# Head and tail of a token mixing with two MLPs on one core: work for tile 1 moved from VectorE to GpSimd, and the last down-projection reordered

## The diff under test

- Tile 0: its own rows of `x` get a semaphore of their own, and VectorE starts with the last tap, which needs only them; GpSimd's two taps are now taps 4 and 5.
- ScalarE loads sigmoid's table behind the second exponential, ahead of the weight splits; the first split of `wo1` moves behind the copies into `xS`; the splits of weights 4 to 7 move one step forward.
- Tile 1: GpSimd forms the softmax sums (seven small operations) ahead of its splits, then the normalised weights, and the last two taps and their sum behind its split 4. VectorE keeps five taps and one addition for GpSimd's part, no longer reduces the rows nor copies the weights. Tile 1 is turned after step 8, as all the others.
- The low parts of the hidden steps 0 and 1 of tile 0 come one step later in VectorE's order.
- The last down-projection does the outputs of the banks 2 and 3 (the last 64) first. They are summed and turned first; the other 128 are copied, summed and turned in two halves, into free banks.

```diff
--- before
+++ after
@@ -43,15 +43,13 @@
-def turning_step(t):
-    return 9 if isinstance(t, int) and t == 0 else 8
+TURNING_STEP = 8
...
-    q = turning_step(t) + 1 if f is None else f + (f > turning_step(t) and not (isinstance(t, int) and t == TILES - 1))
+    q = TURNING_STEP + 1 if f is None else f + (f > TURNING_STEP and not (isinstance(t, int) and t == TILES - 1))
     return ((F1 + 1) * u + q) % 2
...
@@ -115,6 +113,8 @@
+        shared_next = [outs[:, n * TJ * D:(n + 1) * TJ * D].rearrange("p (j d) -> p j d", j=TJ) for n in range(2)]
         ident = sb("ident", [P, P], F32)
...
@@ -223,7 +231,8 @@
                 own = HALO - TJ * t
-                sp.dma_start(xs[:, t, own:, :], x_v[:, 0:TJ * (t + 1), :]).then_inc(x_in[t], 16)
+                sp.dma_start(xs[:, t, own:, :], x_v[:, 0:TJ * (t + 1), :]) \
+                    .then_inc(x_in[t] if t else own_in, 16)
                 for a in (0, SEQ_PARTS):
...
@@ -357,19 +366,42 @@
                                     ALU.subtract).then_inc(shifted, 1)
-            pool.wait_ge(x_in[0], 48)
+            def two_taps(t, dst, taps):
+                pool.wait_ge(x_in[t], 32 + t * 16)
+                for n, k in enumerate(taps):
+                    nc.gpsimd.tensor_tensor(heads(dst[n]), heads(xs[:, t, k:k + TJ, :]), tap_weights(k),
+                                            ALU.mult).then_inc(shared_taps, 1)
+                pool.wait_ge(shared_taps, 3 * t + 2)
+                nc.gpsimd.tensor_tensor(dst[0], dst[0], dst[1], ALU.add).then_inc(shared_taps, 1)
...
             pool.wait_ge(prob_copied, 1)
-            for n, k in enumerate((TAPS - 2, TAPS - 1)):
-                nc.gpsimd.tensor_tensor(heads(shared[n]), heads(xs[:, 0, k:k + TJ, :]), tap_weights(k),
-                                        ALU.mult).then_inc(shared_taps, 1)
-            pool.wait_ge(shared_taps, 2)
-            nc.gpsimd.tensor_tensor(shared[0], shared[0], shared[1], ALU.add).then_inc(shared_taps, 1)
-            for c in range(F1 // CH):
-                for f in range(c * CH, (c + 1) * CH):
-                    split_w1_lo(f)
-                split_wo1_lo(c)
+            pool.wait_ge(own_in, 16)
+            two_taps(0, shared, (TAPS - 3, TAPS - 2))
+            next_rows = tapw[:, HT:2 * HT, :]
+            pool.wait_ge(exp_done, 2)
+            nc.gpsimd.tensor_tensor(tsum[:, :], next_rows[:, :, 0], next_rows[:, :, 1], ALU.add).then_inc(next_sum, 1)
+            for k in range(2, TAPS):
+                pool.wait_ge(next_sum, k - 1)
+                nc.gpsimd.tensor_tensor(tsum[:, :], tsum[:, :], next_rows[:, :, k], ALU.add).then_inc(next_sum, 1)
+            pool.wait_ge(next_sum, TAPS - 1)
+            nc.gpsimd.tensor_scalar_add(tsum[:, :], tsum[:, :], 1e-9).then_inc(next_sum, 1)
+            for f in range(CH):
+                split_w1_lo(f)
+            split_wo1_lo(0)
+            split_w1_lo(CH)
+            pool.wait_ge(att, ATT_OPS + 4)
+            nc.gpsimd.tensor_tensor(prob[:, :, :], next_rows, tsum[:, :].unsqueeze(2).to_broadcast([P, HT, TAPS]),
+                                    ALU.mult).then_inc(next_prob, 1)
+            pool.wait_ge(next_prob, 1)
+            two_taps(1, shared_next, (TAPS - 2, TAPS - 1))
+            for f in range(CH + 1, F1):
+                split_w1_lo(f)
+                if f % CH == CH - 1:
+                    split_wo1_lo(f // CH)
             for r in range(TWOS):
...
@@ -550,8 +582,26 @@
                 last_hi_of(j, TWOS - 1)
-                output2_copy(t)
-                output2_top(t)
+                act.wait_ge(down_done, STEPS1 + TILES * F2)
+                nc.scalar.activation(y_b[:, :], acc[:, 3, :], ACT.Copy, scale=TWO_PI).then_inc(y_copied, 1)
+                act.wait_ge(down_a_done, 2 * TILES)
+                for n in range(2):
+                    cols = slice(n * N // 2, (n + 1) * N // 2)
+                    nc.scalar.activation(y_a[:, cols], acc[:, 1, cols], ACT.Copy, scale=TWO_PI).then_inc(y_copied, 1)
+                act.wait_ge(y_stored, t * 16 + 16 * (TILES + 1))
+                act.wait_ge(turned, t + 1)
+                nc.scalar.activation(ysum[:, :, D:], in_tokens(up[:, 0, :])[:, :, 1, :],
+                                     ACT.Copy).then_inc(turned_top, 1)
+                half = slice(0, TJ // 2)
+                act.wait_ge(last_turned, 1)
+                nc.scalar.activation(ysum[:, half, 0:DB], in_tokens(up[:, 2, :])[:, half, 0, :], ACT.Copy)
+                half = slice(TJ // 2, TJ)
+                act.wait_ge(last_turned, 2)
+                nc.scalar.activation(ysum[:, half, 0:DB], in_tokens(acc[:, 2, :])[:, half, 0, :], ACT.Copy)
+                nc.scalar.activation(ysum[:, half, DB:P], in_tokens(acc[:, 3, :])[:, half, 0, :],
+                                     ACT.Copy).then_inc(turned_top, 1)
...
@@ -563,18 +613,18 @@
             exp_of(1)
+            bring_table(ACT.Sigmoid, 1)
             for f in range(CH):
                 split_w1_hi(f)
-            split_wo1_hi(0)
-            bring_table(ACT.Sigmoid, 1)
             transposed_hi(0, 0, 2)
...
             nc.scalar.activation(xS[0:DB, 0, 0, :], xT[DB:, 0, 0, :], ACT.Copy).then_inc(first_swap_hi, 1)
-            step1(0, 0, 0)
-            step1(0, 0, 1, extra=lambda: (split_w1_hi(4), split_w1_hi(5)))
-            step1(0, 0, 2, extra=lambda: (split_w1_hi(6), split_w1_hi(7)))
+            split_wo1_hi(0)
+            step1(0, 0, 0, extra=lambda: (split_w1_hi(4), split_w1_hi(5)))
+            step1(0, 0, 1, extra=lambda: (split_w1_hi(6), split_w1_hi(7)))
+            step1(0, 0, 2)
...
@@ -622,8 +672,14 @@
+                if o == 8 and isinstance(t, int) and t == 1:
+                    dve.wait_ge(next_prob, 1)
+                if o == 2 and next_one:
+                    dve.wait_ge(next_sum, TAPS)
+                    nc.vector.reciprocal(tsum[:, :], tsum[:, :]).then_inc(att, 3)
+                    return
                 if not (isinstance(t, int) and t == o == 0):
...
@@ -643,9 +699,14 @@
                 elif o == 7 and next_one:
-                    nc.vector.tensor_copy(prob[:, :, :], prob_next)
                     dve.wait_ge(tx_done, t)
                     ins = nc.vector.tensor_tensor(mixed[:, :, :], mixed_next, tap_a[:, :, :], ALU.add)
+                elif o == 12 and isinstance(t, int) and t == 1:
+                    ins = add(tap_b)
+                elif o == 13 and isinstance(t, int) and t == 1:
+                    dve.wait_ge(shared_taps, 6)
+                    add(shared_next[0]).then_inc(att, ATT_OPS - 13)
+                    return
                 elif o == 5:
...
@@ -708,9 +769,12 @@
             mix_two_ahead = {9: (0, 1, 2, 3), 10: (4,), 11: (5, 6)}
-            mix_two_ahead_first = {10: (0, 1, 2, 3, 4), 11: (5, 6)}
             mix_one_ahead = {0: (7, 8), 1: (9,), 2: (10,), 3: (11, 12), 4: (13,), 5: (14,), 6: (15,), 7: (16,)}
-            mix_in_first = {0: (6,), 1: (7,), 2: (8,), 3: (9, 10), 4: (11,), 5: (12,), 6: (13,), 7: (14, 15), 8: (16,)}
+            mix_in_first = {0: (6,), 1: (7,), 2: (8,), 3: (9,), 4: (10,), 5: (11,), 6: (12,), 7: (13,)}
+            def low_part(k, r):
+                dve.wait_ge(hi1, k + 1)
+                nc.vector.tensor_tensor(gl[:, r, :], hid[:, r, :], gh[:, r, :], ALU.subtract).then_inc(lo1, 1)
...
@@ -732,16 +796,21 @@
                 if two_ahead:
-                    for o in (mix_two_ahead_first if first else mix_two_ahead).get(f, ()):
+                    for o in mix_two_ahead.get(f, ()):
                         mix_op(t + 2, u, o)
-                dve.wait_ge(hi1, k + 1)
-                nc.vector.tensor_tensor(gl[:, r, :], hid[:, r, :], gh[:, r, :], ALU.subtract).then_inc(lo1, 1)
-                if f == turning_step(t) and one_ahead:
+                if not (first and f < 2):
+                    if first and f == 2:
+                        low_part(f - 1, r - 1)
+                    low_part(k, r)
+                elif f == 1:
+                    low_part(0, 0)
+                if f == TURNING_STEP and one_ahead:
                     transposed_lo(t + 1, 1 - u, 2 * pair_of(t, u, None))
...
-                dve.wait_ge(x_in[parity], (t - parity) * 8 + 48)
+                dve.wait_ge(x_in[parity], (t - parity) * 8 + (32 + 16 * parity))
...
@@ -807,8 +876,22 @@
                 last_lo_of(F2 - 1)
-                output2_sum(t)
-                output2_bottom(t)
+                dve.wait_ge(y_copied, 4 * TILES - 1)
+                nc.vector.scalar_tensor_tensor(y_b[:, :], acc[:, 2, :], TWO_PI, y_b[:, :], op0=ALU.mult,
+                                               op1=ALU.add).then_inc(acc_free, 2)
+                for n in range(2):
+                    cols = slice(n * N // 2, (n + 1) * N // 2)
+                    dve.wait_ge(y_copied, 4 * TILES + n)
+                    nc.vector.scalar_tensor_tensor(y_a[:, cols], acc[:, 0, cols], TWO_PI, y_a[:, cols], op0=ALU.mult,
```

(80 more changed lines are left out.)

## The program it belongs to

```python
def _attn_ref(x, weight_gen):            # x (2, 4096, 192), weight_gen (2, 4096, 8 heads, 7 taps)
    w = np.exp(weight_gen - np.max(weight_gen, axis=-1, keepdims=True))
    w = w / (np.sum(w, axis=-1, keepdims=True) + 1e-09)
    x_pad = np.concatenate([np.zeros((B, 6, D)), x], axis=1)
    idx = np.arange(S)[:, None] + np.arange(7)[None, :]
    x_unf = x_pad[:, idx, :].reshape(B, S, 7, 8, 24)
    return np.einsum('bshk,bskhg->bshg', w, x_unf).reshape(B, S, D)

def _moe_ref(x, w_gate, w_val, w_out):   # d_ff 1536
    gate = 1.0 / (1.0 + np.exp(-(x @ w_gate)))
    return gate * (x @ w_val) @ w_out

def _moe2_ref(x, w_in, w_out):           # d_ff 2048
    h = x @ w_in
    return (h * np.cos(h)) @ w_out

# the output is _moe2_ref(_moe_ref(_attn_ref(x, weight_gen)))
```

## The kernel as it stood

| | before |
|---|---|
| time, median of 3 runs | 1213.35 us (1213.0 to 1213.78) |
| the profiled execution: time, span | 1213.56 us, 1211.3 us |
| TensorE busy | 1189.9 us, 98% |
| VectorE, ScalarE, GpSimd busy | 906.6, 743.5, 369.6 us |
| chain that ended last, by engine | PE 95%, DVE 3%, DMA 1% |
| granted clock | 0.999 |
| ScalarE, table load at L459 in the prologue | starts at 19.06 us, 1.28 us |
| VectorE, the subtraction at L738: mean of all, and at 37.41 us | 710 ns, 1.50 us |

### One profiled run, no edit

One profiled execution on the slowest core, in us unless ns is written; L12 is line 12 of the kernel. 1 busy time (PEld: TensorE's weight loads), 2 busy tenths in 40 slices (PEclk: granted clock), 3 DMA queues, 4 the chain that ended last, 5 costly groups with the idle time before them and its releaser, 6 DMA issues.

```text
span 1211.3 us, 28386 instructions
## 1 busy us (share of the span) xinstructions
PE 1189.9 (98%) x10792; PEld 1012.1 (84%) x10792; DVE 906.6 (75%) x1397; ACT 743.5 (61%) x1280; POOL 369.6 (31%) x297
## 2 busy tenths in 40 slices
PE   5999999999999999999999999999999999999998
PEld 4778998888888899888888888888888888888886
DVE  8988898888888888888757666666666666666665
ACT  4544545444554445454468777777777777777776
POOL 4400000000000000000035555555555655555553
PEclk9999999999999999999999999999999999999999
DMA  8214221222202221121412212210222222022200
GB/s 222 76 64 112 85 86 35 76 58 84 80 31 70 73 84 50 61 58 52 130 55 79 67 53 65 65 52 26 65 65 58 59 65 63 19 60 65 65 2 27
DMA packets 29158, 80.62 MB, mean 67 GB/s; under 512 B 2500, under 2 KB 17474, under 8 KB 28992
## 3 DMA queue, kind: packets, MB, share of 16 engines
q1 hardware_dynamic: 29120, 80.08, 22.8%
HBM read 49.40 MB, written 18.87 MB: 56 GB/s over the span
## 4 chain that ended last, share of the span: by engine, by line
PE 95%; DVE 3%; DMA 1%; issue 0%; ACT 0%; SPq 0%; DVEq 0%
PE up L920 53%; PE acc L924 42%; PE up L984 1%; DMA xs<-in_x_dram 1%; PE up L995 1%; DVE gl L738 0%; DMA xS<-xT 0%; DVE acc L853 0%; DVE hid L722 0%; DVE tap_b L849 0%; DVE tap_a L849 0%; DVE xT L665 0%; DVE xT L667 0%; DVE mixed L623 0%; DVE tsum L631 0%
## 5 line engine op out<-in xcount | busy, mean ns | idle before, releaser
L382 POOL TENSOR_TENSOR gl<-hid,gh 128x512 fp32r<-128x512 f32 x252 | 321.2, 1296 | 231.6 <-ACT gh L511 231.6
L765 DVE SCALAR_TENSOR_TENSOR tapw<-up,tapw 128x512 f32<-128x512 f32 x256 | 166.1, 686 | 103.5 <-ACT tapw L504 103.4
L920 PE MATMUL up<-xS,w1h 64*128 64x512 f32 x1152 | 237.9, 386 | 0.0
L773 DVE TENSOR_TENSOR hid<-tapw,up 128x512 f32<-128x512 f32 x256 | 164.4, 684 | 80.6 <-ACT tapw L518 80.3
L504 ACT ACTIVATE tapw<-up 128x512 int32<-128x512 f32 x256 | 139.0, 595 | 133.1 <-PE up L920 133.0
L465 ACT ACTIVATE hid<-up 128x512 f32<-128x512 f32 x192 | 114.9, 598 | 169.7 <-PE up L920 169.7
L478 ACT ACTIVATE gh<-hid 128x512 fp32r<-128x512 f32 x192 | 121.5, 633 | 137.6 <-DVE hid L722 137.1
L920 PE MATMUL up<-xT,w1h 64*128 64x512 f32 x1152 | 197.0, 387 | 2.4 <-ACT xT L421 0.9
L924 PE MATMUL acc<-gh,wo 64*128 64x512 f32 x1152 | 198.0, 389 | 0.0
L375 POOL TENSOR_TENSOR w2l<-raw,w2h 128x384 fp32r<-128x384 f32 x8 | 8.1, 1018 | 565.9 <-ACT w2h L405 565.9
L722 DVE TENSOR_TENSOR hid<-hid,up 128x512 f32<-128x512 f32 x192 | 131.3, 684 | 65.7 <-ACT hid L465 64.7
(11 more groups left out here) (108 smaller groups left out, 1964.9 us busy)
## 6 DMA issues: line engine op xcount, KB each, us to landing
xs<-in_x_dram SPq DMA_DIRECT2D x14, 960.0 KB
first_mlp_out<-outs SPq DMA_DIRECT2D x16, 768.0 KB, 3.3
xT<-first_mlp_out SPq DMA_DIRECT2D x16, 768.0 KB, 5.2
xS<-first_mlp_out SPq DMA_DIRECT2D x32, 384.0 KB, 7.2
xS<-xT SPq DMA_DIRECT2D x30, 384.0 KB, 4.9
out_dram<-outs SPq DMA_DIRECT2D x16, 384.0 KB, 2.6
raw<-in_moe_w_in_dram SPq DMA_DIRECT2D x16, 96.0 KB, 3.6
xs<-in_moe_w_out_dram SPq DMA_DIRECT2D x1, 1536.0 KB, 8.7
```

The source lines that it names most:

```text
L382: nc.gpsimd.tensor_tensor(gl[:, r, :], hid[:, r, :], gh[:, r, :], ALU.subtract).then_inc(lo2, 1)
L765: nc.vector.scalar_tensor_tensor(fracs[:, r % 2, h, :], banks_of(r)[:, h, :], QUARTER, turns[:, h, :], op0=ALU.add, op1=ALU.subtract).then ...
L773: nc.vector.tensor_tensor(two(hid, r)[:, h, :], fracs[:, r % 2, h, :], banks_of(r)[:, h, :], ALU.mult).then_inc(prod2_done, 1)
L920: return nc.tensor.matmul(up[:, bank, :], w[low][rows, k, cols], x_part[rows, u, part, :], start=n == 0, stop=n == PASSES - 1)
```

## On the chip

About level: a run takes 0.13% less time than it did.

| | before | after |
|---|---|---|
| time, median of 22 runs each | 1213.23 us (1212.35 to 1214.48) | 1211.69 us (1210.66 to 1212.9) |
| ratio after to before, 95% interval | | 0.9987 (0.9981 to 0.9993) |
| span, of the profiled execution | 1211.3 us | 1209.5 us |
| GpSimd busy, in all | 369.6 us | 379.0 us |
| VectorE busy, in all | 906.6 us | 905.1 us |

What follows compares the result with a forecast made beforehand. TensorE, busy 98% of the span, was taken to bound the kernel; gains only where it waits: 1.6 + 1.6 + 0.6 = 3.8 us, less 0.2 for semaphore hops, 3.6 us, giving 1209.8 us, range 1208.2 to 1211.8.

Steps and rivals of the forecast that it cites:

- Prologue: Before TensorE's first up-projection: VectorE's idle 0.57 us and ScalarE's 1.15 us gap behind the table load shrink or go; gain 1.6 us.
- the first steps: Tile 0's first steps, where TensorE waits for VectorE's hidden product and tile 1's swap: gain 1.6 us.
- Wait for the swap: First steps: TensorE's wait of 1.2 us for the swap of tile 1 goes, as tile 1 is turned a step sooner.
- Wait for the hidden product: First steps: half of TensorE's 0.8 us wait for VectorE's product stays, as GpSimd's new work stretches VectorE's subtraction.
- Epilogue: Serial stretch from the sum at 1205.35 to the last addition's end at 1208.19: working in halves saves 0.6 us.
- The strongest rival: GpSimd, slowed by VectorE, finishes taps late; split 5 and later hold TensorE 4 to 5 us: 1214.5 us; no separate chance.

## Afterwards

### Why the prediction was right in its place and wrong in its size

**Outcome.** Forecast were 1209.8 us, 3.5 us less than the 1213.35 us known for the kernel before, in a range of 1208.2 to 1211.8, and a chance of 0.77 for a gain over 0.2%. Measured were 1211.69 us, ratio 0.9987 (0.9981 to 0.9993): faster, just within the range, but by 0.13%, to which it had given a chance of 0.19.

**The cause.** Nearly all that the first tile was to gain was used up in its steps 1 to 8, because GpSimd's new operations stretched those of VectorE, on which TensorE waits there. With GpSimd's two products and their sum for tile 1 left out, and VectorE's instructions the same in kind and number, the kernel took 1209.15 us, 2.5 us less than with them. That is 3.8 us less than the kernel before beside it (1212.96), close to the 3.6 that the prediction had added up for the whole change: what its sum lacked was the price of these three operations. Against an undisturbed 0.69 us for an operation of 512 columns and 0.95 for one of 768, VectorE's operations in these steps take 7.0 us too long in the changed kernel, 4.6 before, 3.9 with those three left out and 3.9 with the whole share given back to VectorE (added up from the timelines). Giving the share back spares 3.1 us of stretching; it costs VectorE three more operations of 768 columns, 2.9 us, and some small ones. So it made at most a few tenths of a microsecond of difference where that work was done: 1212.07 us on VectorE, 1211.69 on GpSimd, median spans 1209.8 and 1209.5.

**Prologue, 1.6 us: right at TensorE's first up-projection, not shown in the time.** The own rows with their own signal and the earlier table brought it from 21.77 to 19.64 us, of which 0.46 came from logits that happened to land earlier: 1.7 us from the change. But with the earlier start kept and tile 1's work all on VectorE the kernel took 1212.07 us, and with the new epilogue alone 1212.06. In the profiled pair 1.0 us of the head start lasted there, in the medians nothing, so the runs do not show that it shortens the kernel by itself. With GpSimd's new work 1.0 us was left of it and of all that the first steps were to gain.

**Wait for the swap, 1.2 us: right in itself, wrong in the sum.** It went, since the tile is turned a step sooner. But turning it sooner also puts a deadline forward: the last pass of the up-projection of step 8 waits for the mixed tile, and that was done at 48.8 us and held TensorE for 1.3 us (0.2 us with GpSimd's three operations left out). The prediction counted what the earlier turn removes and did not ask whether the mixing, which ended at 51.1 before, would be done by then.

**Wait for the hidden product, half of it to go: this is the step that failed.** Of a wait of 0.8 us for VectorE's product the prediction let half go and half stand for the stretching. It took GpSimd's two products at 3.04 us, the length that they had in the prologue, and so allowed 0.4 us for what cost 2.5. In the prologue neither side is stretched: there VectorE multiplies with weights in PSUM and sums into PSUM. In the steps, from the fourth tap on, both its inputs lie in SBUF. These are VectorE's third tap and GpSimd's two products, in the prologue of the changed kernel:

```profile
9.82 0.95 DVE L932 TENSOR_TENSOR tap_b<-xs,up 128x768 f32<-128x768 f32 x1
...
9.92 3.04 POOL L372 TENSOR_TENSOR hid<-xs,prob 128x768 f32<-128x768 f32 x2
...
13.04 1.81 POOL L375 TENSOR_TENSOR hid<-hid 128x768 f32<-128x768 f32 x1
```

A tap with its weights in SBUF took 1.70 us at 30.04 beside the same kind of product, GpSimd's two products went from 3.04 to 3.50 us and its sum from 1.81 to 2.44; instead of one wait of 0.8 us for the hidden product there were two, 1.1 us in all, and one of 0.6 for a low part. A stretched row of the profile before (1.50 us for a subtraction of 0.69) was read as a small correction, when it was a sign of the price of the whole move. Behind the first up-projection the change was to gain 1.6 us and lost 1.1: it was 2.1 us ahead there, and 1.0 us ahead at the start of the epilogue.

**Epilogue, 0.6 us: right, a little too small.** The stretch from the last down-projection to the store fell from 5.76 to 4.97 us, with the whole change and with the new epilogue alone, which brought 0.9 us by the medians (1212.06 against 1212.96 us).

**The strongest rival, late splits by GpSimd (4 to 5 us, 1214.5 us).** The right engine and the wrong path: in the changed kernel no wait of TensorE names a split. But the splits were not far from it. When ScalarE's high splits went back by one step, TensorE waited 1.8 us for split 5, and the kernel took 1212.04 us; with the old order of VectorE's first low parts it waited 0.8 us for it. The other suspect, ScalarE's stop for the second weight chunk, delayed the up-projection of step 3 by 0.7 us. Without it that of step 6 started no sooner (39.41 us against 39.36), but there the wait for split 5 stood in the way, so what the stop costs beside the stretching is not shown; with the stop still there and GpSimd's three operations gone, step 6 started at 37.74 us.

**What stays open.** Whether GpSimd's sum alone costs more than the addition that it saves: with the sum given to VectorE the kernel took 1211.44 us, which the runs do not tell from 1211.69. What the order of the first low parts is worth: with the old order the kernel took 1211.32 us, 0.4 less, also within what the runs can't tell apart. And what the earlier start is worth by itself.

### What to carry to other kernels

In this kernel, work moved from VectorE to GpSimd came back as longer operations of VectorE wherever these read two operands from SBUF at the same time. Take the price of such a move from a stretch where that is so, and look at the rows of the engine that keeps its work, not only at those of the one that gets it. When a stage is moved forward, list the waits that it had and also the ones that it gives to others: here an avoided wait of 1.2 us became one of 1.3. A head start is worth only what the engine that sets the pace behind it lets through (here 2.1 us became 1.0), so follow it step by step to the next wait.

### What the runs showed of the hardware

VectorE's product with one operand in PSUM never stretched (`hid<-hid,up` took 0.67 to 0.69 us in every run, beside a busy GpSimd too), the operations with both in SBUF did: the subtraction from 0.69 to 1.50 us under a weight split and to 2.33 under GpSimd's sum, which started at 31.00, followed by the next operation at 33.40, while the subtraction begun at 31.66 ended at 33.99, 0.59 us later, about the 0.60 us at which undisturbed subtractions are followed by the next operation. That looks like waiting for GpSimd's instruction to end and then running at full speed, not like two that share a rate. By the Trainium skill, "SBUF — State Buffer", section "Who interferes with whom", a VectorE instruction with two SBUF inputs contends with a GpSimd instruction that reads SBUF, the shared ports are an exclusive lock, and an instruction with at most one SBUF input does not contend unless it runs in a 2-port mode, which copies and casts can enter. The traces agree, with 2.33 and 0.67 us, and in the changed kernel a cast with a single input in SBUF did stretch, to 0.87 us beside a split of GpSimd that ended at 21.30, where the next one took 0.42:

```profile
20.71 0.87 DVE L956 CAST xS<-xT 64x512 fp32r<-64x512 f32 x1
21.61 0.42 DVE L957 CAST xS<-xT 64x512 fp32r<-64x512 f32 x1
```

That the cast ran in such a mode no trace here shows.

The effect goes both ways. GpSimd's split of 384 columns took 1.01 us when VectorE left it alone (at 46.98) and about 1.5 us each in the three from 33.40 (4.55 us in all), so a GpSimd that is kept busy by its backlog seems to keep the stretching going as well: it had no pause from 25.8 to 45.6 us, and the sum of VectorE's excess was 7.0 us.
